# Output weights split on ScalarE and VectorE, and the first bias loads moved into attention's program

**Profiler page.** One profiled execution on the slowest core, in us unless ns is written; L12 is line 12 of the kernel. 1 busy time (PEld: TensorE's weight loads), 2 busy tenths in 40 slices (PEclk: granted clock), 3 DMA queues, 4 the chain that ended last, 5 costly groups with the idle time before them and its releaser, 6 DMA issues. The chain is left out here.

```text
span 1033.5 us, 20652 instructions
## 1 busy us (share of the span) xinstructions
PE 951.3 (92%) x6821; PEld 753.9 (73%) x6822; DVE 481.4 (47%) x1085; ACT 443.4 (43%) x869; POOL 319.8 (31%) x361
## 2 busy tenths in 40 slices
PE   2899789999999998999999999999289999999996
PEld 0355556666666667999998989898277887888875
DVE  7888477777777775512111121211862415511123
ACT  3667267767777774312121212121343425522333
POOL 5000066766676762202020202020412212222221
PEclk8899899999999999999999999999589999999998
DMA  7442633634426213100000000130082514621111
GB/s 223 156 173 106 194 96 72 171 76 124 128 59 180 62 53 84 41 31 1 30 0 30 0 30 0 59 134 30 1 308 97 204 41 150 212 72 41 41 37 30
DMA packets 109795, 92.42 MB, mean 89 GB/s; under 512 B 66684, under 2 KB 84220, under 8 KB 109758
## 3 DMA queue, kind: packets, MB, share of 16 engines
q1 hardware_dynamic: 106238, 81.19, 25.4%
q0 software_dynamic: 3520, 10.75, 3.1%
HBM read 71.58 MB, written 21.12 MB: 90 GB/s over the span
## 5 line engine op out<-in xcount | busy, mean ns | idle before, releaser
L475 POOL TENSOR_TENSOR prob<-t,rinv 128x576 f32<-128x576 f32 x128 | 144.1, 1147 | 180.3 <-DVE rinv L586 175.4
L813 POOL TENSOR_TENSOR hlo<-prod,hhi 128x384 fp32r<-128x384 f32 x48 | 49.0, 1021 | 254.1 <-ACT hhi L832 254.1
L563 DVE CUSTOM_DVE_ANT_1 t<-psS,bias_t 128x576 f32<-128x576 f32 x144 | 104.6, 762 | 27.4 <-PE psS L631 16.0
L504 ACT ACTIVATE t<-t,tmin 128x576 f32<-128x576 f32 x144 | 110.0, 766 | 4.6 <-DVE tmin L563 3.0
L871 DVE TENSOR_TENSOR prod<-left,psS 128x384 f32<-128x384 f32 x48 | 26.6, 554 | 155.8 <-PE psS L924 155.8
L1284 DVE TENSOR_TENSOR htl<-psTO,hth 128x512 fp32r<-128x512 f32 x42 | 28.9, 690 | 145.7 <-ACT hth L1162 145.7
L924 PE MATMUL psS<-xhi,whi 128*128 128x384 f32 x384 | 82.5, 336 | 2.2 <-DVE xhi L858 2.2
L631 PE MATMUL psS<-k,q 64*128 64x288 f32 x512 | 82.6, 440 | 0.5 <-DVE tmin L563 0.2
L924 PE MATMUL psS<-xhi,wlo 128*128 128x384 f32 x384 | 82.0, 334 | 0.0
L924 PE MATMUL psS<-xlo,whi 128*128 128x384 f32 x384 | 81.9, 334 | 0.0
L693 PE MATMUL psTO<-pt,vraw 128*64 128x320 f32 (+1 forms) x512 | 79.3, 420 | 1.7 <-ACT xT L520 0.7
(11 more groups left out here) (187 smaller groups left out, 1914.1 us busy)
## 6 DMA issues: line engine op xcount, KB each, us to landing
xT<-in_moe_w SPq DMA_DIRECT2D x56, 512.0 KB, 5.5
bias_scratch<-bias_t SPq DMA_DIRECT2D x12, 886.5 KB, 3.9
qraw<-in_q SPq DMA_DIRECT2D x64, 128.0 KB, 2.3
bias_t<-bias_scratch SPq DMA_DIRECT2D x16, 288.0 KB, 3.5
x_scratch<-x SPq DMA_DIRECT2D x18, 256.0 KB, 2.0
kraw<-in_k SPq DMA_DIRECT2D x32, 128.0 KB, 2.2
vraw<-in_v SPq DMA_DIRECT2D x32, 128.0 KB, 2.2
bias_t<-bias_scratch SPq DMA_DIRECT2D x16, 256.0 KB, 4.0
```

The lines of the kernel that those rows point to most:

```text
L475: pool.tensor_tensor(prob[:, w, e * S:(e + 1) * S], t[:, w, e, :], rinv[:, w, e:e + 1].broadcast_to([P, S]), ALU.mult).then_inc(normed, 1)
L504: act.activation(t[:, w, e, :], t[:, w, e, :], ACT.Exp, bias=tmin[:, w, e:e + 1], scale=-1.0, accum_out=rsum[:, w, e:e + 1]).then_inc(expe ...
L563: dve.tensor_tensor_reduce(out=t[:, w, e, :].rearrange("p (j a) -> p a j", a=2), in0=psS[:, e, :].rearrange("p (a j) -> p a j", a=2)[:, :, ...
L813: pool.tensor_tensor(hlo[:, f, :], prod[:, f % 2, :], hhi[:, f, :].bitcast(F32), ALU.subtract).then_inc(h_lo, 1)
```

**Old kernel.**

| | before |
|---|---|
| time, median of 3 runs | 1037.58 us (1037.0 to 1037.67) |
| the profiled execution: its own time, span | 1035.27 us, 1033.5 us |
| TensorE (PE) busy | 951.3 us, 92% of the span |
| VectorE (DVE), ScalarE (ACT), GpSimd (POOL) busy | 481.4, 443.4, 319.8 us |
| from 20 to 30 us: PE, DVE, ACT, POOL busy | 3.84, 9.75, 1.50, 5.71 us |
| granted TensorE clock from 20 to 30 us, and from 120 to 130 us | 0.50 and 0.68 of full |

**Task.**

```python
# B, H, S, D = 4, 8, 576, 64; all float32
scores = q @ k^T / sqrt(D)
x = log1p(|i - j|) / log1p(max(i, 1))            # position bias, S x S
bias = relu(x[..., None] @ w1 + b1) @ w2         # S x S x H
attn = softmax(scores + bias) @ v                # then (B*S) x (H*D)
h = ((x @ moe_w1) * (x @ moe_w2)) @ moe_w3       # 2304 x 1024
x = h @ moe_w_out                                # 2304 x 512
out = moe2(x)                                    # 8 experts, top 1, gated
```

**Change tried.** The split of `moe_w_out` into `wout_hi` and `wout_lo` leaves GpSimd, where it was one copy and one subtraction of 128x4096, and becomes eight copies on ScalarE and eight subtractions on VectorE, at fixed steps. The first product waits tile by tile. `LAG` is 6 where it was 8. Two tiles of `moe_w3` and the first pair's queries, keys and values are issued between the stores of the bias. SyncE's wait for the stores and the fifteen loads of the first bias tiles move from the end of the bias program to the start of attention's.

```diff
@@ -77,7 +77,10 @@
     CR = 3
     CHUNKS = NM // CR
     WR = 4
-    LAG = 8
+    LAG = 6
+
+    HI_AT = {2: (0, 1), 3: (2, 3), 4: (4, 5), 5: (6, 7)}
+    LO_AT = {3: (0,), 4: (1,), 5: (2,), 6: (3,), 7: (4, 5), 8: (6, 7)}
 
     room, at = a.bias_t[:, :, :, :].rearrange("p e t n -> p (e t n)"), 0
     parts = []
@@ -101,7 +104,8 @@
     ident_0, ident_1 = sem("ident_0"), sem("ident_1")
     w2_zero, q_zero, w2_ok, slope_ok, shift_mm, shift_ok = (sem(x) for x in ("w2_zero", "q_zero", "w2_ok", "slope_ok", "shift_mm", "shift_ok"))
     hid_act, hid_dve, hid_used, staged = sem("hid_act"), sem("hid_dve"), sem("hid_used"), sem("staged")
-    stored = [sem("stored0"), sem("stored1")]
+    stored = a.stored = [sem("stored0"), sem("stored1")]
+    a.stores = CHUNKS // 2
     w3_tr, w3_hi, w3_lo, wo_hi, wo_lo = (sem(x) for x in ("w3_tr", "w3_hi", "w3_lo", "wo_hi", "wo_lo"))
     w3o_mm, w3o_hi_ok, w3o_lo_ok = (sem(x) for x in ("w3o_mm", "w3o_hi_ok", "w3o_lo_ok"))
     psS, psT, psO = a.psS, a.psT, a.psO
@@ -142,11 +146,8 @@
             sp.dma_start(b1c[:, :], by_row(a.b1, 1)).then_inc(tab_in, 16)
             sp.dma_start(w2c[:, :], by_row(a.w2, H)).then_inc(w2_in, 16)
             sp.dma_start(wout[:, :, :], a.moe_w_out.rearrange("(t p) n -> p t n", p=P)).then_inc(wo_in, 16)
-            for mt in range(WR):
+            for mt in range(WR // 2):
                 load_w3(mt)
-            sp.wait_ge(q_zero, 2)
-            load_qk(sp, a, 0, 0, 0)
-            load_v(sp, a, 0, 0, 0)
             for c in range(CHUNKS):
                 sp.wait_ge(staged, (c + 1) * CR)
                 to = bass.AP(a.bias.tensor, c * CR * RR * ROW, [[PITCH, P], [RR * ROW, CR], [1, BW]])
@@ -155,10 +156,13 @@
                     if turned_at((c + 1) * CR - 1) == mt - WR or turned_at((c + 1) * CR - 2) == mt - WR or turned_at((c + 1) * CR - 3) == mt - WR:
                         sp.wait_ge(w3_tr, 2 * (mt - WR) + 2)
                         load_w3(mt)
-            for k in range(2):
-                sp.wait_ge(stored[k], 16 * (CHUNKS // 2))
-            for qt in range(QT):
-                load_bias(sp, a, 0, qt)
+                if c + WR // 2 < WR:
+                    load_w3(c + WR // 2)
+                if c == WR // 2:
+                    sp.wait_ge(q_zero, 2)
+                    load_qk(sp, a, 0, 0, 0)
+                if c == WR // 2 + 1:
+                    load_v(sp, a, 0, 0, 0)
 
         @block.gpsimd
         def _(pool):
@@ -170,10 +174,6 @@
             pool.wait_ge(ident_0, 1)
             pool.affine_select(out=a.ident[:, :], in_=a.ident[:, :], compare_op=ALU.not_equal, fill=1.0, base=0,
                                pattern=[[-1, P]], channel_multiplier=1).then_inc(ident_1, 1)
-            pool.wait_ge(wo_in, 16)
-            pool.tensor_copy(wout_hi[:, :, :], wout[:, :, :]).then_inc(wo_hi, 1)
-            pool.wait_ge(wo_hi, 1)
-            pool.tensor_tensor(wout_lo[:, :, :], wout[:, :, :], wout_hi[:, :, :].bitcast(F32), ALU.subtract).then_inc(wo_lo, 1)
 
         @block.scalar
         def _(act):
@@ -199,6 +199,9 @@
             for step in range(STEPS + 2):
                 if step < NM:
                     hidden(step)
+                for kt in HI_AT.get(step, ()):
+                    act.wait_ge(wo_in, 16)
+                    act.activation(wout_hi[:, kt, :], wout[:, kt, :], ACT.Copy).then_inc(wo_hi, 1)
                 if step >= 2:
                     if turned_at(step - 2) is not None:
                         split_w3(turned_at(step - 2))
@@ -261,6 +264,9 @@
                     hidden(step)
                 if step <= NM:
                     place(step - 1)
+                for kt in LO_AT.get(step, ()):
+                    dve.wait_ge(wo_hi, kt + 1)
+                    dve.tensor_tensor(wout_lo[:, kt, :], wout[:, kt, :], wout_hi[:, kt, :].bitcast(F32), ALU.subtract).then_inc(wo_lo, 1)
                 if step >= 2:
                     if turned_at(step - 2) is not None:
                         split_w3(turned_at(step - 2))
@@ -291,16 +297,18 @@
 
             def times_wout(mt, quarter):
                 if quarter == 0:
-                    pe.wait_ge(w3_lo, mt * 2 + 2)
-                    if mt == 0:
-                        pe.wait_ge(wo_hi, 1)
+                    pe.wait_ge(w3_hi, mt * 2 + 2)
                     if mt >= 2:
                         pe.wait_ge(w3o_lo_ok, mt - 1)
                 ops = [(x, y, kt) for x, y in ((w3t_hi, wout_hi), (w3t_lo, wout_hi), (w3t_hi, wout_lo)) for kt in range(KF)]
                 for z in range(quarter * 6, quarter * 6 + 6):
                     x, y, kt = ops[z]
-                    if mt == 0 and z == 2 * KF:
-                        pe.wait_ge(wo_lo, 1)
+                    if mt == 0 and z < KF:
+                        pe.wait_ge(wo_hi, kt + 1)
+                    if z == KF:
+                        pe.wait_ge(w3_lo, mt * 2 + 2)
+                    if mt == 0 and z >= 2 * KF:
+                        pe.wait_ge(wo_lo, kt + 1)
                     last = pe.matmul(psO[:, mt % 2, :], x[:, mt % 2, kt, :], y[:, kt, :], start=(z == 0), stop=(z == len(ops) - 1))
                 if quarter == 3:
                     last.then_inc(w3o_mm, 1)
@@ -437,6 +445,10 @@
                 sp.wait_ge(biased, (c * (B * QT) - QT + qt + 1) * 2)
                 load_bias(sp, a, c, qt)
 
+            for k in range(2):
+                sp.wait_ge(a.stored[k], 16 * a.stores)
+            for qt in range(QT):
+                load_bias(sp, a, 0, qt)
 
             load(1, 0)
             load_values(1, 0)
```

**Estimate beforehand.** It took TensorE's 11.29 us stall behind VectorE's rows and GpSimd's split, and the seam's 7.36 us of bias-load issues, as bounds. -14.3 + 1.6 + 2 = -10.7 us gave 1027 us, range 1022.5 to 1031.

**Effect.** The edit saved 1.4% of the run time.

| | before | after |
|---|---|---|
| time, median | 1037.29 us (1036.5 to 1037.67, 4 runs) | 1023.18 us (1020.82 to 1024.41, 4 runs) |
| the profiled execution: its own time, span | 1035.27, 1033.5 us | 1022.79, 1021.0 us |
| GpSimd busy | 319.8 us | 306.7 us |
| ScalarE, VectorE busy | 443.4, 481.4 us | 447.1, 475.4 us |

The kernel is faster: the ratio of the times is 0.9864, 95% interval 0.9848 to 0.988, or 14.1 us.

A forecast was written before the change was run, and what follows sets the result against it.

The forecast's parts named there:

- The stall: Early bias stage: TensorE idles 11.29 us behind VectorE's two ReLU rows of step 3; about 11.3 us taken out.
- The new tile work and the earlier products, let cancel: Bias stage: sixteen tile operations, about 10 us over both engines, against output-weight products starting two steps earlier; taken to cancel.
- Attention's start, predicted near 110 us: Seam to attention: last product ends near 108, attention starts at about 110 where it was 124.28; -14.3 us.
- The first bias tile's wait, +1.6 us: Attention's start: first bias tile lands 5.0 us after it, where its first use came 3.4 us after; +1.6 us.
- The second pair's queries and keys, +2 us: In attention: issued behind all bias loads, 7.4 us later in attention's own time; TensorE waits +2 us for them.
- The way to a slower kernel: Bias stage and seam: 10 us tile work and 7.4 us issues fully waited out, 11.3 off; 1043.7 us, slower 0.03.

**Why the prediction was right.**

The prediction was 1027 us, 10.6 below the 1037.58 us that it started from; measured were 1023.18 us, 14.1 below. The main cause of the gain is the one it named: VectorE no longer waits behind GpSimd's split of the output weights, which gives 9.08 of the 14.83 us that are won up to attention's first use of the bias, and 8.6 of the 14.1 us of the time. Before, GpSimd split the output weights in one copy of 3.60 us and one subtraction of 8.86 us, and two of VectorE's ReLU rows, half a microsecond each otherwise, took 3.13 and 9.03 us beside them, as the timeline and the view of that source line of the kernel before show:

```profile
...
13.16 3.60 POOL L174 CAST wout_hi<-xT 128x4096 fp32r<-128x4096 f32 x1 [11.05 <-DMA xT<-in_moe_w_out]
...
13.49 0.50 DVE L230 TENSOR_SCALAR bias_t<-psS,shift 128x280 f32<-128x280 f32 x1
...
L217 DVE TENSOR_SCALAR hid<-bias_t,b1n x2: 3133/6082/9031, 13.9 to 17.0; 128x528 f32<-128x528 f32 x2
...
```

With the split put back whole on GpSimd in the changed kernel, the stall returned (12.53 us for the two rows) and the time rose from 1023.18 to 1031.75 us. With the split on GpSimd in eight pieces, the time was 1023.07 us.

**Where the 14.8 us up to attention's first use of the bias come from.** One profiled execution of each kernel gives a chain of four, the parts added one after the other:

| kernel | first use of the bias, us | step |
|---|---|---|
| before | 127.69 | |
| first bias loads moved into attention's program | 125.97 | 1.72 |
| and the products with the output weights earlier, the loads of `moe_w3`, queries, keys and values between the stores (split whole on GpSimd) | 121.94 | 4.03 |
| and split in eight on ScalarE and VectorE: the changed kernel | 112.86 | 9.08 |

**The stall.** The prediction took 11.3 us of TensorE's waiting out, all of it. Right in kind. The split's move is worth 9.08 us at the first use: the stall of about 11.5 us (12.53 - 1.01) less 2.3 us that were lost again by TensorE's first product with the output weights (it came at 25.28 us instead of 34.47, so 9.19 us earlier). These 2.3 us are put down to the new tile work; they are a difference, and no run shows them by themselves. What the prediction said of the reason was too wide, though: it took the stall out because the work leaves GpSimd. Eight short GpSimd instructions do as well. A ReLU row of VectorE waited for the one GpSimd instruction in progress, and no longer. The Trainium skill, page "SBUF — State Buffer", section "Who interferes with whom", says that a VectorE operation in a two-port mode and a GpSimd operation exclude each other for a whole instruction, by who issues first, and that one with at most one SBUF input outside those modes is not held. The traces agree: rows read from SBUF took up to 9.04 us behind the whole split and up to 1.48 behind the pieces, while evacuations from PSUM kept their time: 0.50 us for 280 columns beside the whole copy (the row above), 0.48 for 264 beside the pieces.

**The new tile work and the earlier products, let cancel.** The sixteen tile operations have the size that was taken, about 10 us over both engines (two copies in 1.15 us, a subtraction in 0.68). By these numbers the two nearly cancel: the 2.3 us of delay at the first product, against 2.46 us at the last one, which the start two steps earlier is worth (last evacuation at 108.96 us with the later start, 106.50 with the earlier). The last product came 12.87 us earlier, where 11.3 were predicted. Of the table's middle step of 4.03 us, the earlier start is 2.22 by the first use of the bias; what is left, about 1.8 us, belongs to the order of the loads of `moe_w3`, queries, keys and values and to the products' first quarter waiting for the high part alone. These two were not tried apart.

**Attention's start, predicted near 110 us.** It came at 108.15, 1.5 us of the difference from the last product and the rest from a shorter seam (0.3 us where 0.7 was taken): the bias program now ends with the last evacuations of the products, and not with SyncE's 7.4 us of issues. This term hangs on the others. The loads' move alone is worth 1.72 us, and as the last part of the change 6.15 us: in the kernel before, the issues began at 116.23 us and the program's last evacuation ended at 120.69, so that 4.5 of their 7.4 us cost nothing:

```profile
...
120.00 0.69 DVE L243 TENSOR_TENSOR w3o_lo<-psTO,w3o_hi 128x512 fp32r<-128x512 f32 x1 [5.86 <-ACT w3o_hi L196]
...
```

With the rest of the change, the products behind the last bias rows become 18 where they were 30. With the loads put back into the bias program of the changed kernel, their issues began at 107.53 us and the last evacuation ended at 108.16, so that only 0.6 us of them was hidden, and the time was 1027.37 us.

**The first bias tile's wait, +1.6 us.** The prediction had the tile land 5.0 us after attention's start. Measured +1.3: the first use comes 4.71 us after attention's start (112.86 - 108.15) where it came 3.41 after it.

**The second pair's queries and keys, +2 us.** The prediction had TensorE wait for these loads, which are issued behind the bias loads. This term was wrong: it is 0. The second pair's first transposes wait 1.72 us, and for VectorE, where they waited 2.08 us for VectorE before; they come 15.1 us earlier, no less than the first use. The loads were there, but with little to spare: the last was issued at 121.95 us, the loads of that line landed within 1.9 to 2.1 us in this stretch, so at about 124.0, and the transposes began at 124.21. With this term left out, 1.9 us more at attention's start and 0.3 less for the first tile's wait, the prediction's sum becomes the 14.8 us of the trace.

**From there to the end.** The profiled execution keeps 12.5 of the 14.8 us. The stretch from the first use to the end is 905.8 us before (1033.5 - 127.69) and 908.1 after, but it does not follow the change: it is 906.1 us with the split in eight pieces on GpSimd and with the loads back, and 907.9 to 908.3 with the products two steps later, with the split whole on GpSimd and with the loads moved alone. The bilinear stage's products show 1.4 us of it; the section on the hardware tells what was seen there, and the rest was not followed. All misses of the sum lie on one side, 10.7 us against 14.8. These 2.3 us, of which the prediction knew nothing, brought the time nearer to its 1027 us, and that part is luck.

The way to a slower kernel, all tile work on the path and the loads' issues waited out in full, did not come about: attention's first use of the bias needs only the first three of the fifteen loads, and came at 112.86 us while the issues ran to 115.54.

**What to carry to other kernels.**

When VectorE's elementwise work from SBUF runs beside GpSimd, look at the longest GpSimd instruction and not at GpSimd's busy time: cutting it into pieces can remove the stall without moving any work to a busier engine. Before issuing loads at the end of a program, ask who ends that program; their issue time at the seam costs what is left after the last compute, so the same move can be worth 1.7 us or 6 us depending on the rest. Transfers that only a later tile needs can stand behind the urgent ones, as far as the trace shows their first use to be off.

**What the runs showed of the hardware.**

A ReLU row of 528 columns from SBUF takes about 0.5 us on VectorE (1.01 us for two), while an evacuation of 512 columns from PSUM takes 0.74 us. The Trainium skill, page "VectorE: DVE Perf Modes", section "Mode 2×_2P — use both read ports for one tensor", has the first as a form that uses both read ports and the second as one that can't; it is the first that GpSimd held.

The clock that TensorE was granted differed at the bilinear stage's start between executions. The windows view gives, for each stretch, its length and each engine's busy time (PE, PEld, DVE, ACT, POOL, with counts), then the granted clock, the DMA share and GB/s. The kernel before:

```profile
...
401.40:406.40 5.00, 4.98 (x28) 4.84 (x29) 4.44 (x6) 1.33 (x3) 0.00 (x0) 1.00 0.80 208
...
```

the changed kernel:

```profile
...
386.50:391.50 5.00, 5.00 (x20) 5.00 (x21) 3.99 (x5) 0.80 (x2) 0.00 (x0) 0.66 0.80 213
...
```

and the one with the split in eight pieces on GpSimd:

```profile
...
387.10:392.10 5.00, 4.98 (x28) 4.84 (x29) 4.45 (x6) 1.34 (x3) 0.00 (x0) 1.00 0.79 212
...
```

At 0.66 of the 2.4 GHz level, so partly at the lower one of 1.2 GHz, TensorE does 20 products in the 5 us where it does 28 at full clock, and that stage's products span 299.7 us (386.5 to 686.2) where they span 298.3 (401.4 to 699.7). With the bias loads moved alone the clock there was 0.66 as well, as it was with the products two steps later and with the split whole on GpSimd; with the loads back it was 1.00. So of seven profiled executions three had the full clock there, and they are the three with 905.8 to 906.1 us from the first use of the bias to the end. What TensorE did ahead of it does not tell them apart: in all seven it had been busy for about 2.8 of the 5 us before and waited 2.21 us for VectorE. Why one execution falls into it and another not stays open.

Attention's start shows the clock too. After 4.95 us of idle TensorE the granted clock was 0.50 in the kernel before, and the first nine transposes took 0.77 us:

```profile
...
124.20:127.70 3.50, 3.29 (x34) 2.82 (x36) 1.38 (x5) 1.21 (x4) 0.00 (x0) 0.50 0.88 228
...
```

In the changed kernel, after 1.68 us of idling, it was 1.00, and the same transposes took 0.49 us:

```profile
...
108.10:112.80 4.70, 2.50 (x36) 1.64 (x36) 1.28 (x4) 1.10 (x4) 0.00 (x0) 1.00 0.72 201
...
```

It did not stay at 1.00. Behind 2.64 us in which TensorE waited for the first bias tile's addition, the clock fell to 0.50, later than in the kernel before:

```profile
...
115.00:120.00 5.00, 4.27 (x30) 2.61 (x30) 3.92 (x13) 2.01 (x7) 3.31 (x3) 0.50 0.93 278
...
```

Early in the bias stage, where the stall was, the granted clock from 20 to 30 us was 0.50 in the kernel before, behind 11.29 us of idling, and 1.00 in the changed kernel. What that is worth within the 9.08 us was not tried apart.
